# Two-part gating, packed slot tables and an even tile count in an attention and two-layer expert kernel

## The diff under test

It has three parts.

- **Gating in two parts.** The gating and the records become the functions `gating(part, cols)` and `records(part, cols)` over a range of columns. Part 0 covers the 21 columns of the first seven experts, and stands inside the last step of the first layer, behind the last weight half of that layer and ahead of the four that the second layer's first tile needs; part 1 covers the last 3 columns. One table set of ACT that holds both Exp and Ln is loaded ahead of the first layer, and the noise of the last expert has its own semaphore. GpSimd clears only the 16 record columns of `x2`, and not `partial`.
- **Packed tables.** `row_hot` is viewed as, and `row_hot2`, `tile_hot` and `tile_val` are laid out as, [..., 24 token columns] with the token column innermost, and all that `hots` compares and multiplies is bf16 (`row_b`, `tile_b`, `iota_rows`, `col_b`), `iota_rows` being a new constant of 128 x 24 that GpSimd writes at the start. PE now reads both operands of L844 with a step of 24 elements, 48 bytes, and waits for both halves of a table. The position is picked over an operand with the expert innermost. The first layer has tables of its own (`taken_hot`, `taken_val`).
- **Even tile count.** Two tiles stand ahead of the loop and two behind, and `pairs` is (count + 1) // 2 less two, so 2 ((count + 1) // 2) tiles run. There can be 32 tiles where there were 31, so 64 slot columns where there were 62. The expert of each tile is worked out behind the tables, and the number of turns behind `slot_now`; the first fetches wait for a semaphore of their own, `slots_ready`.

The diff, cut:

```diff
-    TILES = 2 * N // TILE + E - 1
+    TILES = 2 * N // TILE + E
...
-            return eng.value_load(pairs_i[0:1, 0:1], min_val=2 * N // TILE // 2 - 1, max_val=(TILES - 3) // 2)
+            return eng.value_load(pairs_i[0:1, 0:1], min_val=2 * N // TILE // 2 - 2, max_val=TILES // 2 - 2)
...
+            pool.wait_ge(s1_ready, E * FT)
+            nc.gpsimd.memset(x2[:, :, :, DM:ROW], 0.0).then_inc(x2_cleared, 1)
+            pool.wait_ge(x2_cleared, 1)
...
-            nc.gpsimd.memset(x2[:], 0.0).then_inc(x2_cleared, 1)
-            nc.gpsimd.memset(partial[:], 0.0).then_inc(x2_cleared, 1)
...
-            pool.wait_ge(tiles_ready, 1)
+            pool.wait_ge(slots_ready, 1)
...
         def tiles(eng, tile, pairs):
 
-            tile(0, 0, True, 0)
+            for par in range(2):
+                tile(par, par, True, 0)
             with eng.Fori(0, pairs) as g:
-                tile(2 * g + 1, 1, True, g)
-                tile(2 * g + 2, 0, True, g + 1)
-            tile(2 * pairs + 1, 1, True, pairs)
-            tile(2 * pairs + 2, 0, False, pairs + 1)
+                for par in range(2):
+                    tile(2 * g + 2 + par, par, True, g + 1)
+            for par in range(2):
+                tile(2 * pairs + 2 + par, par, par == 0, pairs + 1)
...
-            pe.wait_ge(owner_up, 1)
+            pe.wait_ge(owner_up, 2)
...
+            for pick, (rows, values) in enumerate(((row_hot.rearrange("p c r -> p (c r)").rearrange("p (r c) -> p r c", c=COLS), tile_val), (row_hot2, tile_val2))):
+                pe.wait_ge(hot_up, E + 2 * pick + 2)
...
-                    if c % (COLS // 2) == 0:
-                        pe.wait_ge(hot_up, E + 2 * pick + c // (COLS // 2) + 1)
-                    last = nc.tensor.matmul(bank[0][:, 0:2 * SLOTS], rows[:, c, :], values[:, c, :, :],
+                    last = nc.tensor.matmul(bank[0][:, 0:2 * SLOTS], rows[:, :, c], values[:, :, :, c],
...
             def hots(k):
 
-                rows, values = (row_hot, tile_val) if k == 0 else (row_hot2, tile_val2)
-                link(V.tensor_tensor(tile_hot[:], tile_f[:, k, :].unsqueeze(2).to_broadcast([P, COLS, SLOTS]),
-                                     iota_f[:, 0:SLOTS].unsqueeze(1).to_broadcast([P, COLS, SLOTS]), ALU.is_equal))
-                link(V.tensor_scalar(values[:, :, 0, :], tile_hot[:], iota_p1[:, 0:1], None, ALU.mult))
-                link(V.tensor_tensor(values[:, :, 1, :], tile_hot[:], col_f[:].unsqueeze(2).to_broadcast([P, COLS, SLOTS]), ALU.mult))
-                half = COLS // 2
-                for cols in (slice(0, half), slice(half, COLS)):
-                    V.tensor_tensor(rows[:, cols, :], row_f[:, k, cols].unsqueeze(2).to_broadcast([P, half, P]),
-                                    iota_f[:].unsqueeze(1).to_broadcast([P, half, P]), ALU.is_equal).then_inc(hot_up, 1)
+                rows, values = (row_hot.rearrange("p c r -> p (c r)").rearrange("p (r c) -> p r c", c=COLS), tile_val) if k == 0 else (row_hot2, tile_val2)
+                link(V.tensor_tensor(tile_hot[:], tile_b[:, k, :].unsqueeze(1).to_broadcast([P, SLOTS, COLS]),
+                                     iota_rows[:, 0:SLOTS, :], ALU.is_equal))
+                link(V.tensor_scalar(values[:, 0, :, :], tile_hot[:], iota_p1[:, 0:1], None, ALU.mult))
+                link(V.tensor_tensor(values[:, 1, :, :], tile_hot[:], col_b[:].unsqueeze(1).to_broadcast([P, SLOTS, COLS]), ALU.mult))
+                for half in range(2):
+                    part = slice(half * P // 2, (half + 1) * P // 2)
+                    V.tensor_tensor(rows[:, part, :], row_b[:, k, :].unsqueeze(1).to_broadcast([P, P // 2, COLS]),
+                                    iota_rows[:, part, :], ALU.is_equal).then_inc(hot_up, 1)
...
+            def gating(part, cols):
...
+                def best_of(values, peak, out):
+                    link(V.tensor_reduce(peak, values, AX.X, ALU.max))
+                    link(V.tensor_tensor(out, values, peak.unsqueeze(2).to_broadcast([P, n, E]), ALU.is_equal))
+                    link(V.tensor_tensor(work[:, cols, :], out, by_expert(order_w[:]), ALU.mult))
+                    link(V.tensor_reduce(colt[0][:, cols], work[:, cols, :], AX.X, ALU.max))
+                    link(V.tensor_tensor(out, work[:, cols, :], by_col(colt[0]), ALU.is_equal))
+
+                z, values, one = logits2[:, cols, E:2 * E], noisy[:, cols, :], hot[:, cols, :]
+                dve.wait_ge(g2_copied, cols.stop)
+                link(V.tensor_scalar(z_abs[:, cols, :], z, -1.0, None, ALU.mult))
+                V.tensor_tensor(z_abs[:, cols, :], z_abs[:, cols, :], z, ALU.max).then_inc(z_up, 1)
+                dve.wait_ge(exp_up, part + 1)
+                V.tensor_scalar(work[:, cols, :], z_exp[:, cols, :], 1.0, None, ALU.add).then_inc(z_up, 1)
+                dve.wait_ge(z_up, 2 * part + 2)
+                link(V.tensor_scalar(one, work[:, cols, :], 1.0, None, ALU.is_equal))
+                link(V.scalar_tensor_tensor(z_abs[:, cols, :], work[:, cols, :], -1.0, one, ALU.add, ALU.add))
+                link(V.reciprocal(z_abs[:, cols, :], z_abs[:, cols, :]))
+                link(V.tensor_tensor(z_abs[:, cols, :], z_abs[:, cols, :], z_exp[:, cols, :], ALU.mult))
...
+                if part == 0:
+                    dve.wait_ge(noise_in, 16 * LATE)
+                else:
+                    dve.wait_ge(noise_last, 16 * TPE)
+                link(V.tensor_tensor(values, values, noise_g[:, cols, :], ALU.mult))
+                link(V.tensor_tensor(values, values, logits2[:, cols, 0:E], ALU.add))
+                best_of(values, colt[1][:, cols], hot1[:, cols, :])
+                link(V.scalar_tensor_tensor(values, hot1[:, cols, :], -3e38, values, ALU.mult, ALU.add))
+                best_of(values, colt[2][:, cols], hot2[:, cols, :])
...
+            def records(part, cols):
...
+                one = hot[:, cols, :]
+                dve.wait_ge(pair_exp, part + 1)
+                link(V.tensor_scalar(two[:, 0, cols], two[:, 1, cols], 1.0, 1e-9, ALU.add, ALU.add))
+                link(V.reciprocal(two[:, 0, cols], two[:, 0, cols]))
+                link(V.tensor_tensor(two[:, 1, cols], two[:, 1, cols], two[:, 0, cols], ALU.mult))
+                link(V.tensor_tensor(work[:, cols, :], hot1[:, cols, :], by_col(two[:, 0, :]), ALU.mult))
+                link(V.tensor_tensor(one, hot2[:, cols, :], by_col(two[:, 1, :]), ALU.mult))
+                link(V.tensor_tensor(record[:, cols, 0:E], work[:, cols, :], one, ALU.add))
+                V.tensor_copy(record[:, cols, E:E + 1], token_f[:, cols].unsqueeze(2)).then_inc(record_up, 1)
...
+                    if k is None and wk is not None and s == 2:
+                        gating(0, slice(0, LATE))
...
+            records(0, slice(0, LATE))
+            gating(1, slice(LATE, COLS))
+            records(1, slice(LATE, COLS))
...
             for pick, pick_hot in enumerate((hot1, hot2)):
-                link(V.tensor_tensor(wide[1][:], wide[0][:], pick_hot[:].rearrange("p c e -> p e c"), ALU.mult))
-                link(V.tensor_reduce(pos_f[:, pick, :], wide[1][:].rearrange("p e c -> p c e"), AX.X, ALU.add))
+                link(V.tensor_tensor(work[:], wide[0][:].rearrange("p e c -> p c e"), pick_hot[:], ALU.mult))
+                link(V.tensor_reduce(pos_f[:, pick, :], work[:], AX.X, ALU.add))
+            split_pos(2, row_b, tile_b)
+            for pick in range(2):
+                hots(pick)
...
             link(V.tensor_scalar(expert_f[:], expert_f[:], -1.0, None, ALU.add))
-
...
-            for pick in range(2):
-                hots(pick)
             dve.wait_ge(token_sums, E + 1)
...
+            V.tensor_copy(slot_now[:].rearrange("p a h -> p (a h)"), slot_f[:, 0:4]).then_inc(slots_ready, 1)
+
...
-            V.tensor_copy(slot_now[:].rearrange("p a h -> p (a h)"), slot_f[:, 0:4]).then_inc(tiles_ready, 1)
+            link(V.tensor_tensor(pairs_f[:], et[2][:, E - 1:E], et[1][:, E - 1:E], ALU.add))
+            link(V.tensor_scalar(pairs_f[:], pairs_f[:], 1.0, None, ALU.add))
+            link(V.tensor_copy(pairs_u[:], pairs_f[:]))
...
+            link(V.tensor_scalar(pairs_i[:], pairs_f[:], -2.0, None, ALU.add))
...
+            V.tensor_tensor(tile_of[:], expert_f[:].unsqueeze(2).to_broadcast([P, TILES, E]),
+                            iota_f[:, 0:E].unsqueeze(1).to_broadcast([P, TILES, E]), ALU.is_equal).then_inc(tiles_ready, 1)
...
+            nc.scalar.preload_act_table_set("natural_log_exp_and_others")
```

153 lines of the change are left out of this document (75 added, 78 removed).

## The computation

```
logits = x @ w_gate
noise_scale = np.log1p(np.exp(x @ w_noise))
noisy_logits = logits + noise_scale * noise
top2 = np.argpartition(-noisy_logits, 2, axis=1)[:, :2]
top2_w = softmax of the two noisy logits
for e in range(E):
    for k in range(2):
        mask = top2[:, k] == e
        h = np.maximum(x[mask] @ w1[e], 0.0)
        out[mask] += top2_w[mask, k, None] * (h @ w2[e])
```

## Where the time went without the edit

| what | value |
|---|---|
| median of 3 runs | 1430.89 us (1430.78 to 1433.11) |
| the profiled execution's own time | 1426.65 us |
| its span in the profile | 1424.9 us |
| PE busy | 1268.4 us (89%) |
| DVE busy | 952.5 us (67%) |
| ACT busy | 594.2 us (42%) |
| POOL busy | 294.3 us (21%) |

### Profiler output for the unedited kernel

How to read it: one execution, slowest core, us unless ns; L and a number is a source line. 1 busy time by engine, 2 the same in 40 slices (tenths; PEclk the granted TensorE clock), 3 DMA queues, 4 the chain that set the end, 5 groups by cost and what they waited for, 6 DMA issues and landing times.

```text
span 1424.9 us, 28417 instructions
## 1 busy us (share of the span) xinstructions
PE 1268.4 (89%) x9825; PEld 1125.7 (79%) x9825; DVE 952.5 (67%) x1904; ACT 594.2 (42%) x1252; POOL 294.3 (21%) x345
## 2 busy tenths in 40 slices
PE   7999962599989999889249999999999999999997
...
DMA packets 174760, 154.62 MB, mean 109 GB/s; under 512 B 105581, under 2 KB 138349, under 8 KB 174704
## 3 DMA queue, kind: packets, MB, share of 16 engines
...
...
## 4 chain that ended last, share of the span: by engine, by line
issue 38%; PE 31%; DVE 12%; POOL 10%; DMA 6%; ACT 2%; POOLq 1%; DVEq 0%; SPq 0%; ACTq 0%
PE bank L730 6%; PE bank L750 5%; POOL partial L400 3%; DMA out<-result,token_now 3%; PE bank L612 3%; POOL out L404 3%; DMA xg<-x_dram,token_of 3%; PE bank L621 2%; PE bank L600 2%; POOL held L382 2%; PE bank L682 2%; POOL x L386 2%; PE bank L636 2%; PE bank L696 1%; PE bank L629 1%
## 5 line engine op out<-in xcount | busy, mean ns | idle before, releaser
L536 DVE TENSOR_TENSOR w_part<-w_sb,w_part 128x1024 fp32r<-128x1024 f32 x296 | 361.1, 1223 | 113.8 <-ACT w_part L530 105.4
L530 ACT CAST w_part<-w_sb 128x1024 fp32r<-128x1024 f32 x296 | 307.0, 1046 | 215.1 <-PE bank L890 169.7
L873 PEld LDWEIGHTS bank<-x2T,w_part 128*128 128x128 f32 x2784 | 339.2, 193 | 4.0 <-DVE x2T L1332 1.8
L873 PE MATMUL bank<-x2T,w_part 128*128 128x256 f32 x2784 | 340.1, 284 | 1.4 <-DVE x2T L1332 1.4
L890 PE MATMUL bank<-w_part,h2T 128*128 128x512 f32 x1392 | 323.2, 391 | 0.0
L890 PEld LDWEIGHTS bank<-w_part,h2T 128*128 128x128 f32 x1392 | 259.2, 188 | 52.6
L750 PE MATMUL bank<-w_part,hT 128*128 128x512 f32 x576 | 155.3, 409 | 8.2 <-DVE w_part L536 8.2
L730 PE MATMUL bank<-xgT,w_part 128*128 128x384 f32 x768 | 146.4, 345 | 2.6 <-DVE hT L1040 1.8
...
L1544 ACT ACTIVATE h2T<-bank 128x512 fp32r<-128x512 f32 x116 | 69.3, 597 | 174.8 <-PE bank L873 174.8
L730 PEld LDWEIGHTS bank<-xgT,w_part 128*128 128x128 f32 x768 | 135.8, 192 | 5.0 <-DVE hT L1040 1.6
L1338 DVE SCALAR_TENSOR_TENSOR h2T<-bank,h2T 128x512 fp32r<-128x512 f32 x116 | 80.2, 692 | 86.0 <-ACT h2T L1544 86.0
(10 more groups left out here) (256 smaller groups left out, 1341.9 us busy)
## 6 DMA issues: line engine op xcount, KB each, us to landing
...
x<-y_dram,slot_now POOLq DMA_INDIRECT x58
```

The lines of the kernel that those rows point to most:

```text
L530: scalar.copy(split_part(0, c), raw_part(c)).then_inc(hi_ready[c], 1)
L536: nc.vector.tensor_tensor(split_part(1, c), raw_part(c), split_part(0, c).bitcast(F32), ALU.subtract).then_inc(lo_ready[c], 1)
L873: last = nc.tensor.matmul(bank[2 + g % 2][:, at:at + TILE], w1_part[a][:, kt, f * P:(f + 1) * P], x2T[b][:, kt, :], start=(f % 2 == 0 and ...
```

## Forecast, written ahead of the run

Bounds: PE's 23.3 us turns per tile in the second layer, and one DVE chain between the layers. Terms summed to -39.05 against the profiled 1426.65, giving 1387.6; plus the 4.24 offset, 1391.8 us. Range 1387 to 1398.5.

## Measured

Faster: a run takes 2.7% less time than it did.

The changed kernel takes 1393.34 us (median of 4 runs, 1392.41 to 1394.59), the kernel before beside it 1432.0 (1430.78 to 1435.6). The ratio is 0.9726, with a 95% interval of 0.9708 to 0.9743: 39 us less. (Ratios and intervals here are those on record with each result; the quotient of the two medians can differ a little from them.) The forecast was 1391.8.

The account below looks back on a forecast made before the run.

Parts of the forecast that it names:

- offset between profile and median: Whole kernel: the median of the runs taken to lie 4.24 us above the profiled execution, added to the sum.
- One turn: Second layer's tile loop: 28 tiles run where 29 ran, saving one whole 23.3 us turn of PE.
- Gating and records: DVE from part 1's first step to the ranks: 7.0 us where it was 13.80, so -6.8 us.
- The cover: End of first layer: part 0 takes 9.5 us, hidden in DVE's idle time, done before the last columns come.
- Positions: Picking positions between the layers: with the expert innermost, the second pass falls from 0.62 to 0.36; -0.5 us.
- tiles' experts: DVE between the layers: 3.07 us leaves the chain, into the wait for PE and behind `slot_now`; -3.1 us.
- Tables: DVE's table comparisons and multiplications: bf16 halves time per value, 15.02 to 8.8 us; -6.2, between +0.2 and -8.4.
- PE behind the tables: Second choice's 24 table matmuls all follow its last half: 3.0 us where DVE waited 1.52, so +1.5.
- The rival: Table matmuls: PE reads the strided operand slowly, 1.7 times, adding 2.7 us for 1394.5; chance 0.12.
- `slot_of` behind `slot_now`: DVE's way to `slot_now`: `slot_of` and a memset move behind it, shortening 726.94 to 728.54 by 0.35 us.
- To the first tile: From `slot_now` to PE's first transposes and `x2T`: unchanged, 0, with 1.1 us to spare for DVE's moved work.
- Ahead of the gap: Before the last logits copy: one more linked copy, +0.2 us; faster taken tables in the first layer, -0.5.

Follow-up runs that it names:

- groups of 2: Changed kernel with token columns of the bf16 tables in groups of 2, PE stepping 4 bytes and waiting by half table: 1387.44 us (0.9675), again 1387.24 (0.9681).

## Review

### Why the prediction was right, and where it was not

The sign and the size were right: 1391.8 forecast, 1393.34 measured. So was the mechanism of the main terms, a turn saved and a shorter chain on DVE. Term by term it was less good, and that the total came so close was in part luck: one term was 3.9 us too hopeful, the sum against the profile 7 us, and the offset between profile and median made up for it.

- **One turn, -23.3:** right; the turn is 23.28, and alone it gives 22.8 to 28.2.
- **Gating and records, -6.8:** -6.69. The cover held: part 0 took 10.0 us from 670.34 (9.5 taken), ACT's exp had 0.54 us to spare (0.6), DVE 1.37 (1.7).
- **Positions, -0.5, and tiles' experts, -3.1:** -0.30 and -3.07. The reduction fell to 0.35, but the multiplication, which now reads with a long step, rose from 0.50 to 0.62.
- **Tables, -6.2:** -6.17. The comparison takes 0.96 us, the number worked out from half the f32 slope. That the time per value would be halved was taken there without a row; the runs show it.
- **PE behind the tables, +1.5:** this is the step that failed. It measured +5.4. "24 x 0.122 (128 columns) + 0.1 = 3.0" took the price of the strided weights for both operands. With the moving operand's step at 16 bytes or more a matmul costs 0.233 to 0.238, and because the first choice's 24 matmuls (5.6 us) no longer fit under the second choice's tables (4.4), the queue adds to the tail. The rival had the mechanism, with a price of +2.7 by DVE's factor of 1.7; the factor is 2.0 (0.233 against 0.114) and the price was +3.9. Of the +5.4, some 1.3 is the wait for whole tables, which the term had; what it lacked is the moving operand's step, and that it went without a price rested on the weights' row alone.
- **`slot_of` behind `slot_now`, -0.35:** -0.35.
- **To the first tile, 0:** -0.96, by GpSimd's issues. That DVE's heavy instructions had stood beside the first two was in the trace of before, and the prediction did not ask what moving them would free. It also used up most of the slack that the term had counted on: DVE, done with the halves and `meta`, waited 0.42 us for `x2T` where 1.1 had been taken.
- **The first turn:** +0.9 in these two profiles, not in the sum. Its 96 matmuls took 13.17 to 14.49 us over all profiles. A kernel profiled twice gave nearly the same each time, 14.10 and 14.03 for the changed one, 13.18 and 13.29 for groups of 2, so it is hardly noise; but the kernel with the gating in one part, whose tables are those of the changed one, had 13.17. What sets it stays open.
- **Ahead of the gap, -0.3:** can't be told. DVE's first step behind the last logits copy came at 688.29 against 685.47. It came at 687.56 with the same kernel again and between 687.23 and 702.08 in the others. The taken table's comparison did fall, from 0.280 us to 0.233:

```profile
L1062 DVE TENSOR_TENSOR taken_hot<-tile_f,iota_f 128x72 bf16<-128x72 f32 x8 | 1.9, 233 | 0.3
```

The stretch thus gave 12.1 us, not 15.5, and the two profiled executions differ by 32.1 us (1426.65 and 1394.59), while the medians differ by 38.7. The sum against the profile was 7 us too hopeful, and the offset of 4.24 us between profile and median was not a constant: the second profile lay 1.3 us over its median, so the offset was 5.5 too high. The two errors nearly cancelled. (The stretch is 3.4 of the 7; the later last logits copy, 3.1 against the forecast, and the first turn, 0.9, add to it, and the turns behind it gave 0.4 back.) A turn and the stretch make 35.4 us; the intervals of the two timings of the changed kernel are 36.8 to 41.8 and 35.7 to 41.7. Where the remaining microseconds come from, if they are there, stays open.

**The best version** is the one with groups of 2: 1387.44 and 1387.24 us, 0.9675 and 0.9681, below both kernels. With the first turn's 0.9 us and the stretch's 4.9 it lies 5.8 below the changed kernel in the traces, 5.9 and 7.0 in the medians.
